# A fused FFT filter and two-layer MoE kernel: tile 0's and 1's squares on ScalarE, the last two filter chunks added on TensorE, weight preparation spread

## What was changed

- The squares of tiles 0 and 1 move from GpSimd to ScalarE. Tile 0's two square tiles are summed over features by two fp32 matmuls directly, without the add and the split on GpSimd. They come one chunk earlier, and so does the square root.
- In chunks 14 and 15 the products are four full-width ones instead of six, not swapped. Step 3 takes both product tiles in two matmuls that accumulate, the second with a row-swapped table loaded for it, so GpSimd adds nothing there.
- On VectorE, tile 0's reciprocal comes before chunk 14's products, and the rest of its normalisation before chunk 15's. On TensorE, `fifth(0)` moves ahead of chunk 15's step 3, and `sums(1)` to just behind `open1(1)`.
- Weight work is spread. The mixes of the last two of six `gv_raw` pairs move from VectorE to GpSimd. The six `dn_low` on VectorE move from two bunches (four and two) to one or two at a time, four of them in steps 2 to 5.
- ScalarE no longer loads the Silu function ahead of time in chunk 14; `root(1)` comes before `silu(0, 0)`.

```diff
@@ -52,6 +52,7 @@
 A11C, A12C, A22C, S3C, S1C, S2C, S4C = range(7)
 B11C, B21C, B22C, T1C, T2C, T3C, T4C = range(7)
+MIX1 = ((S1C, A22C, S3C, ALU.add), (S3C, A11C, S3C, ALU.subtract), (S2C, S1C, A11C, ALU.subtract), (S4C, A12C, S2C, ALU.subtract))
 FACTORS1 = {1: (A11C, B11C), 2: (A12C, B21C), 3: (S4C, B22C), 4: (A22C, T4C), 5: (S1C, T1C), 6: (S2C, T2C), 7: (S3C, T3C)}
 RUN_ORDER = [(0, 0), (1, 0), (0, 1), (1, 1), (2, 0), (2, 1)] + [(s, half) for s in range(3, RUNS) for half in range(HALVES)]
 RUNS_AT = ((3, 4), (5,), (6,), (7,), (8, 9), (10,), (11,), (12, 13), (14,), (15,), (), ())
@@ -157,6 +158,11 @@
         ss_hi = of_xn("ss_hi", [P, 2 * MAX2], F32R, 4 * HB)
         ss_lo = of_xn("ss_lo", [P, 2 * MAX2], F32R, 7 * HB)
         rms = of_xn("rms", [P, 2 * MAX2], F32, 9 * HB)
+        sq1 = at("sq1", [P, HALVES, 2 * MAX2], F32, OFF_H + 8 * KB)
+        rms1 = at("rms1", [P, 2 * MAX2], F32, OFF_ST)
+        ss_hi1 = at("ss_hi1", [P, 2 * MAX2], F32R, OFF_ST + 2 * KB)
+        ss_lo1 = at("ss_lo1", [P, 2 * MAX2], F32R, OFF_ST + 4 * KB)
+        swapped = at("swapped", [P, P], F32, OFF_PR + 6 * KB)
         h = [at(f"h{i}", [P, 2, 2, MAX2], F32, OFF_H + 4 * HB * i) for i in range(3)]
         h_lo = [at(f"h_lo{i}", [P, 2, 2, MAX2], F32R, OFF_H + 4 * HB * i) for i in range(3)]
...
@@ -276,6 +283,18 @@
             return bank[b][:].rearrange("p (u c) -> p u c", u=2)[:, :, 0:w]
+        def rms_of(t):
+            return rms1 if t == 1 else rms[t % 2]
+        def ss_of(t):
+            return (ss_hi1, ss_lo1) if t == 1 else (ss_hi[t % 2], ss_lo[t % 2])
+        def sq_of(t):
+            return sq1 if t == 1 else sq[t % 2]
+        def direct(q):
+            return {ALL - 2: spec, ALL - 1: prod}[q]
         def is0(t, n=0):
             return isinstance(t, int) and t <= n
@@ -329,6 +348,8 @@
                 if q >= 5:
                     load_gv(q - 5)
             load_x(8)
+            for dp in range(2):
+                sp.dma_start(swapped[dp * NR:(dp + 1) * NR], tab[(1 - dp) * NR:(2 - dp) * NR, TB3:TB4]).then_inc(swapped_in, 16)
             store_w(0, 0)
             sp.dma_start(consts[:], small).then_inc(consts_in, 16)
             load_x(9)
@@ -479,6 +500,14 @@
                                               start=(c == 0), stop=(c == 1))
                 mm.then_inc(s2_mm, 1)
+            def step3_direct(q, dp):
+                pe.wait_ge(swapped_in, 32)
+                pe.wait_ge(p_done, 6 * q + 3 * dp + 3)
+                pe.wait_ge(w_done, 2 * q + dp)
+                nc.tensor.matmul(bank[6][:, 0:COLS], tabs[:, TB3:TB4], direct(q)[:, dp, 0], start=True, stop=False)
+                nc.tensor.matmul(bank[6][:, 0:COLS], swapped[:], direct(q)[:, dp, 1], start=False, stop=True).then_inc(s3_mm, 1)
             def step3(q, dp):
                 pe.wait_ge(spec_done, 2 * q + dp + 1)
                 if q or dp:
@@ -492,25 +521,33 @@
                 pe.wait_ge(z_in[s % 2][half], 16 * (s // 2 + 1))
                 if i:
                     pe.wait_ge(y_done, i)
-                if s == 3 and half == 0:
-                    pe.wait_ge(sqrt_done, 1)
+                if s in (2, 3) and half == 0:
+                    pe.wait_ge(sqrt_done, s - 1)
                 for k in range(GROUPS):
                     mm = nc.tensor.matmul(bank[7][:, k * BM:(k + 1) * BM], z_ring[:, s % 2, half, k], s4m,
                                           start=True, stop=True)
                 mm.then_inc(s4_mm, 1)
             def sums(t):
-                b = 7 if t == 0 else 6
-                pe.wait_ge(ssl_done, t + 1)
+                b = 7 if t <= 1 else 6
+                cols = slice(0, 2 * half2(t))
                 if t == 0:
-                    pe.wait_ge(y_done, 5)
-                elif t == 1:
+                    pe.wait_ge(ones_set, 1)
+                    pe.wait_ge(sq_first, 2)
+                    pe.wait_ge(y_done, 4)
+                    nc.tensor.matmul(bank[b][:, cols], ones[:], sq[0][:, 0, cols], start=True, stop=False)
+                    nc.tensor.matmul(bank[b][:, cols], ones[:], sq[0][:, 1, cols], start=False, stop=True).then_inc(sum_mm, 1)
+                    return
+                pe.wait_ge(ssl_done, t)
+                if t == 1:
+                    pe.wait_ge(y_done, 6)
+                elif t == 2:
                     pe.wait_ge(w_done, 2 * ALL)
                 else:
                     pe.wait_ge(sqrt_done, t)
-                cols = slice(0, 2 * half2(t))
-                nc.tensor.matmul(bank[b][:, cols], ones_r[:], ss_hi[t % 2][:, cols], start=True, stop=False)
-                nc.tensor.matmul(bank[b][:, cols], ones_r[:], ss_lo[t % 2][:, cols], start=False, stop=True).then_inc(sum_mm, 1)
+                hi, lo = ss_of(t)
+                nc.tensor.matmul(bank[b][:, cols], ones_r[:], hi[:, cols], start=True, stop=False)
+                nc.tensor.matmul(bank[b][:, cols], ones_r[:], lo[:, cols], start=False, stop=True).then_inc(sum_mm, 1)
             def split_product(acc, hi, lo, xh, xl, first, final, shared=False):
                 nc.tensor.matmul(acc, hi, xh, start=first, stop=False, skip_group_check=shared)
@@ -611,27 +648,26 @@
                 if q == 12:
                     step4(1, 1)
                 if q == 13:
+                    sums(0)
+                if q == 14:
                     step4(2, 0)
                 step3(q - 1, 0)
                 step1(q + 1, 0)
                 step1(q + 1, 1)
-                if q == 14:
-                    sums(0)
                 step3(q - 1, 1)
             step2(ALL - 1)
-            step3(ALL - 2, 0)
-            step3(ALL - 2, 1)
+            step4(2, 1)
+            step3_direct(ALL - 2, 0)
+            step3_direct(ALL - 2, 1)
             open1(0)
-            step3(ALL - 1, 0)
             sixth(0)
-            step3(ALL - 1, 1)
             fifth(0)
-            pe.wait_ge(sqrt_done, 1)
-            step4(2, 1)
+            step3_direct(ALL - 1, 0)
+            step3_direct(ALL - 1, 1)
             open1(1)
+            sums(1)
             seventh(0)
             close1(0)
-            sums(1)
             sixth(1)
             fifth(1)
@@ -754,7 +790,10 @@
             def gv_high(c):
-                a.wait_ge(gv_mixed, 4 * (c // 2 + 1))
+                if c < 8:
+                    a.wait_ge(gv_mixed, 4 * (c // 2 + 1))
+                else:
+                    a.wait_ge(gv_mixed_late, 4 * (c // 2 - 3))
                 if c < 5:
                     a.wait_ge(p_done, 6 * (9, 10, 10, 11, 11)[c])
                 elif c < 9:
@@ -766,10 +805,19 @@
                 cols = slice(2 * j * DIM, 2 * (j + 1) * DIM)
                 nc.scalar.copy(down_hi[:, cols], down_raw[:, cols]).then_inc(dn_hi_done, 1)
+            def square_first(t, k):
+                a.wait_ge(y_done, (4, 6)[t])
+                if t:
+                    a.wait_ge(s1_mm, 2 * (ALL - 1))
+                nc.scalar.activation(sq_of(t)[:, k, 0:2 * half2(t)], y[:, k, ring(t)], ACT.Square).then_inc(sq_first, 1)
             def root(t):
                 a.wait_ge(sum_mm, t + 1)
+                if t == 1:
+                    a.wait_ge(p_done, 6 * (ALL - 2))
                 cols = slice(0, 2 * half2(t))
-                nc.scalar.activation(rms[t % 2][:, cols], bank[7 if t == 0 else 6][:, cols], ACT.Sqrt, bias=eps,
+                nc.scalar.activation(rms_of(t)[:, cols], bank[7 if t <= 1 else 6][:, cols], ACT.Sqrt, bias=eps,
                                      scale=1.0 / DIM).then_inc(sqrt_done, 1)
             def xn_high(t, part):
@@ -851,13 +899,16 @@
                     copy_y(0, 1)
                 if q == 12:
                     copy_y(1, 1)
+                    square_first(0, 0)
                 if q == 13:
+                    root(0)
+                if q == 14:
                     copy_y(2, 0)
                 w_out_copy(q - 1, 0)
+                if q == 12:
+                    square_first(0, 1)
                 u_out(q + 1, 0)
                 u_out(q + 1, 1)
-                if q == 14:
-                    root(0)
                 w_out_copy(q - 1, 1)
                 if q == 10:
                     gv_high(0)
@@ -868,32 +919,35 @@
                     nc.scalar.activation(spare[:, 0:1], ones[:, 0:1], ACT.Sqrt)
                 if q == 12:
                     gv_high(3)
+                if q == 13:
                     gv_high(4)
-                if q == 13:
-                    for j in range(4):
-                        dn_high(j)
+                    dn_high(0)
+                    dn_high(1)
                 if q == 14:
-                    nc.scalar.activation(spare[:, 1:2], ones[:, 0:1], ACT.Silu)
+                    dn_high(2)
+                    dn_high(3)
+                    gv_high(5)
+            copy_y(2, 1)
+            xn_high(0, 0)
             w_out_copy(ALL - 2, 0)
+            xn_high(0, 1)
             w_out_copy(ALL - 2, 1)
-            xn_high(0, 0)
-            xn_high(0, 1)
             xn_high(0, 2)
```

(133 more changed lines are left out.)

## The computation

```python
def _attn_ref(x, filt_r, filt_i):          # x is 2 x 3008 x 256
    X = np.fft.rfft(x, axis=1)
    F = (filt_r + 1j * filt_i)[None, :, :]
    return np.fft.irfft(X * F, n=x.shape[1], axis=1).astype(np.float32)

def _moe_ref(x, w_gate, w_val, w_out, rms_g):   # 6016 tokens, 256 -> 1536 -> 256
    rms = np.sqrt(np.mean(x * x, axis=-1, keepdims=True) + 1e-06)
    xn = x / rms * rms_g
    g = xn @ w_gate
    silu = g * (1.0 / (1.0 + np.exp(-g)))
    return (silu * (xn @ w_val) @ w_out).astype(np.float32)

def _moe2_ref(x, w_in, w_out, s, b):            # 256 -> 2048 -> 256
    r = np.maximum(x @ w_in, 0.0)
    return ((s * (r * r) + b) @ w_out).astype(np.float32)

# reference: _moe2_ref(_moe_ref(_attn_ref(x)))
```

## Baseline

| What | Value |
|---|---|
| Median of 3 runs | 1220.29 us (1218.48 to 1221.23) |
| Profiled execution | 1213.9 us, span 1212.1 us |
| PE busy | 1176.9 us (97%) |
| DVE busy | 937.1 us (77%) |
| ACT busy | 814.8 us (67%) |
| POOL busy | 277.8 us (23%) |
| Granted TensorE clock, mean | 0.992 |

### Its profile

How to read it: one execution, slowest core, us unless ns; L and a number is a source line. 1 busy time by engine, 2 the same in 40 slices (tenths; PEclk the granted TensorE clock), 3 DMA queues, 4 the chain that set the end, 5 groups by cost and what they waited for, 6 DMA issues and landing times.

```text
span 1212.1 us, 22107 instructions
## 1 busy us (share of the span) xinstructions
PE 1176.9 (97%) x7792; PEld 1061.5 (88%) x7792; DVE 937.1 (77%) x1353; ACT 814.8 (67%) x1329; POOL 277.8 (23%) x284
## 2 busy tenths in 40 slices
PE   8986999999999999999999999999999999999997
PEld 5656999999999999999989889999999999999997
DVE  5788978878778787787877667778777778777776
ACT  3475665665656656666565567887788778778776
POOL 7676634433443334432211000000000000000000
PEclk9997999999999999999999999999999999999999
DMA  9862011203112021120000640111011000101100
GB/s 319 258 197 83 23 44 53 89 20 97 45 53 96 36 74 50 48 87 18 1 19 29 275 148 1 36 35 35 1 34 34 17 17 34 34 0 34 36 18 18
DMA packets 37748, 77.06 MB, mean 64 GB/s; under 512 B 3360, under 2 KB 24480, under 8 KB 37024
## 3 DMA queue, kind: packets, MB, share of 16 engines
q1 hardware_dynamic: 37664, 75.95, 18.9%
HBM read 45.79 MB, written 30.15 MB: 63 GB/s over the span
## 4 chain that ended last, share of the span: by engine, by line
PE 88%; DVE 4%; issue 3%; POOL 2%; ACT 1%; DMA 1%; SPq 0%; DVEq 0%; ACTq 0%; POOLq 0%
PE bank L516 21%; PE bank L518 21%; PE bank L517 21%; PE bank L714 6%; PE bank L713 6%; PE bank L712 6%; PE bank L498 2%; PE bank L465 1%; PE bank L486 1%; PE bank L476 1%; DVE h L1138 1%; DVE h_lo L1143 1%; POOL gv_lo L1346 1%; POOL spec L1339 1%; DMA f<-filt 1%
## 5 line engine op out<-in xcount | busy, mean ns | idle before, releaser
L516 PE MATMUL bank<-xn_hi,gv_hi 128*128 128x250 f32 (+1 forms) x1008 | 286.5, 284 | 3.8 <-DVE xn_lo L1104 2.6
L517 PE MATMUL bank<-xn_lo,gv_hi 128*128 128x250 f32 (+1 forms) x1008 | 283.3, 281 | 0.0
L518 PE MATMUL bank<-xn_hi,gv_lo 128*128 128x250 f32 (+1 forms) x1008 | 282.4, 280 | 0.0
L935 ACT CAST rt_hi<-right 128x750 fp32r<-128x750 f32 (+1 forms) x192 | 177.5, 930 | 82.5 <-DVE right L1203 53.2
L1211 DVE TENSOR_TENSOR rt_lo<-right,rt_hi 128x750 fp32r<-128x750 f32 (+1 forms) x192 | 204.6, 1072 | 25.9 <-ACT rt_hi L935 22.6
L516 PEld LDWEIGHTS bank<-xn_hi,gv_hi 128*128 128x128 f32 x1008 | 191.8, 190 | 12.9 <-issue 3.8
L517 PEld LDWEIGHTS bank<-xn_lo,gv_hi 128*128 128x128 f32 x1008 | 192.1, 191 | 8.0 <-issue 0.6
L518 PEld LDWEIGHTS bank<-xn_hi,gv_lo 128*128 128x128 f32 x1008 | 192.5, 191 | 0.0
L714 PE MATMUL bank<-rt_hi,out_both 128*128 128x250 f32 (+1 forms) x672 | 187.9, 280 | 0.0
L713 PE MATMUL bank<-rt_lo,out_both 128*128 128x250 f32 (+1 forms) x672 | 187.1, 278 | 0.0
L827 ACT CAST h_hi<-h 128x500 fp32r<-128x500 f32 (+1 forms) x144 | 88.4, 614 | 144.1 <-DVE h L1131 90.9
(11 more groups left out here) (109 smaller groups left out, 2178.1 us busy)
## 6 DMA issues: line engine op xcount, KB each, us to landing
out_both<-wrec SPq DMA_DIRECT2D x8, 896.0 KB, 8.4
x_ring<-x SPq DMA_DIRECT2D x16, 384.0 KB, 7.7
f<-filt SPq DMA_DIRECT2D x8, 768.0 KB, 10.0
by_j<-w_b SPq DMA_DIRECT2D x4, 1536.0 KB, 6.3
z_ring<-by_j SPq DMA_DIRECT2D x32, 192.0 KB, 4.1
mid<-staged SPq DMA_DIRECT2D x20, 250.0 KB, 2.4
yin<-mid SPq DMA_DIRECT2D x10, 500.0 KB, 3.7
out<-staged SPq DMA_DIRECT2D x20, 250.0 KB, 2.1
```

The lines of the kernel that those rows point to most:

```text
L516: nc.tensor.matmul(acc, hi, xh, start=first, stop=False, skip_group_check=shared)
L517: nc.tensor.matmul(acc, hi, xl, start=False, stop=False, skip_group_check=shared)
L518: return nc.tensor.matmul(acc, lo, xh, start=False, stop=final, skip_group_check=shared)
L935: nc.scalar.copy(rt_hi[p % 2][:, a0:a1, 0:h], right[p % 2][:, a0 + 1:a1 + 1, 0:h]).then_inc((rh1_done, rh2_done)[part], 1)
```

## Timing with the edit

Faster: a run takes 0.61% less time than it did.

The changed kernel took 1210.28 us (median of 4, 1209.25 to 1212.59) against 1220.12 us before (median of 4, 1218.48 to 1221.23). The ratio on record is 0.9939 with a 95% interval of 0.992 to 0.9958. Run again later it took 1208.17 us (median of 5) against 1216.27 us, a ratio of 0.994 (0.9921 to 0.996). They take fast executions only, which leaves out one of 2329.25 us among the ten of the kernel with the weight work alone.

The account below looks back on a forecast made before the run. TensorE was taken to bound the kernel almost everywhere (busy 97% of the span), except 90 to 120 us, which is VectorE's. The sum was 1220.3 - 9.5 + 1.5 = 1212.3 us, range 1207 to 1216.5 us.

Parts of the forecast that it names:

- The front part: Between 90 and 120 us: the wait for chunk 15's products nearly gone, some clock kept, 5 to 6 us.
- The form of the products: Chunks 14 and 15: forecast before its own run, direct instead of swapped products worth 1 to 2 us.
- two products fewer for each half chunk: Chunks 14 and 15: the change drops two products and the GpSimd add for each half chunk; no separate size.
- The weight part: Ahead of the first down projection: taking 5.53 us of low parts and 3.51 us of mixes away gives another 4 us.
- What is given back: Steps 2 to 5: four low parts return at 1.4 us each on a nearly full VectorE, costing 1 to 2 us.
- The clock: Between 90 and 120 us: clock of 0.67, 0.82 and 0.66 slows matmuls; some regained within the 5 to 6 us.
- the wait of 2.59 us for tile 0's tokens: First of two TensorE waits: stays roughly as is, because about 2 us of added work makes TensorE arrive later.
- The 3.31 us reciprocal: On VectorE: taken out of the chain between the two TensorE waits by doing it a chunk earlier.
- The wait of 4.45 us for the sum of chunk 15's products: Second of two TensorE waits: goes nearly whole, with some clock kept, 5 to 6 us.
- The way to no gain that I had named: VectorE limits after 120 us, low parts cost 5.5 us, fp32 matmuls and squares delay chunks 12 to 15 by 4: 1220.5 us.
- the 9.5 - 1.5 = 8.0 us of the prediction: Whole forecast: 9.5 us gained up to the first down projection, 1.5 us returned by low parts in steps 2 to 5.

Follow-up runs that it names:

- the kernel with the weight work alone: Kernel before with the last two pairs mixed on GpSimd and the down weights' low parts spread, nothing else: 1216.62 us, ratio 0.9992.
- the kernel before with the added loads: Kernel before plus two loads of the swapped table behind the ninth input load, which nothing reads: 1216.08 us in one execution.

## Looking back

### Why the prediction was right

I had predicted 1212.3 us; the kernel took 1210.28 us (ratio 0.9939, interval 0.992 to 0.9958). The main cause of the gain is that VectorE, at the end of the front, has less work to do ahead of the results that TensorE waits for. From the start of VectorE's products of chunk 13 to the first down projection the kernel before takes 44.6 us and the changed one 35.1 us in both of its traces, 9.4 us less before rounding. Of these, 4.1 us are lost again when the weight work alone goes back to VectorE, and 2.8 to 3.2 us when the products of the last two chunks alone do. If these parts add, 2.1 to 2.6 us are left for the squares on ScalarE, the early reciprocal and TensorE's new order, none of which was tested by itself. When tile 0's result is copied out, 8.0 us of the 9.4 are left (97.4 against 89.4 us).

**The front part, expected at 5 to 6 us, is worth 5.3 us.** With the weight work put back on VectorE and the rest of the change kept, the distance to the first down projection was 39.2 us against 44.6 us. The form of the products carries about half of it. With the swapped products and the GpSimd add put back and all else kept, it was 37.9 to 38.3 us in two runs, 2.8 to 3.2 us longer than with the whole change, more than the 1 to 2 us that I had given it. Part of this is indirect: behind the add, GpSimd's weight mixes run while VectorE mixes and splits tile 0's tokens, which takes 6.3 instead of 2.6 us. I had also counted two products fewer for each half chunk; it is one (three become two).

**The weight part, expected at 4 us, is worth 4.1 us on top of the front part, but 2.9 us alone.** The kernel with the weight work spread and nothing else took 0.9992 of the time of before (0.998 to 1.0004), and copied tile 0 out only 1.0 us earlier, where the weight work on top of the rest brings 2.6 us there. In that kernel GpSimd mixes weights while VectorE normalises tile 0 (88.15 to 92.02 us), two token mixes on VectorE take 1.70 instead of 0.76 us, and the wait for the tokens grew from 2.59 to 3.94 us.

**What is given back, expected at 1 to 2 us, is 1.4 us.** That is 9.4 us of gain at the first down projection less 8.0 us at tile 0's copy. It comes with the spread weight work: with that put back on VectorE, the 5.3 us of the front part are whole at tile 0's copy. VectorE's timeline of the changed kernel around 130 us shows how.

```profile
127.23 1.62 DVE L1203 TENSOR_TENSOR h<-h,c 128x508 f32<-128x508 f32 x1
128.78 1.64 DVE L1131 TENSOR_TENSOR down_lo<-down_raw,down_hi 128x512 fp32r<-128x512 f32 x1
...
130.34 0.73 DVE L1146 SCALAR_TENSOR_TENSOR y<-y,consts,rms 128x500 f32<-128x500 f32 x1
130.99 0.67 DVE L1208 TENSOR_TENSOR h_lo<-h,h_hi 128x508 fp32r<-128x508 f32 x1
```

The `h_lo` at 130.99 frees the down projection, and a spread `down_lo` of 1.64 us stands ahead of it. TensorE's timeline has the waits that follow:

```profile
131.76 0.47 PE L553 MATMUL bank<-h_hi,down_hi 128*128 128x508 f32 x1 [0.93 <-issue]
141.92 0.47 PE L553 MATMUL bank<-h_hi,down_hi 128*128 128x508 f32 x1 [1.25 <-issue]
```

With a third of 0.89 us at 160.20 us the projections wait for 3.1 us up to tile 0's copy, against 1.6 us in the kernel before (0.67 and 0.88 us); the difference of 1.5 us accounts for the 1.4 us given back.

**The clock, which I had counted as a part of the gain, is worth nothing measurable in the kernel before.** I had written that the low granted clock (0.67, 0.82 and 0.66 in the three tens behind 90 us) slows the stretch, and that some of it would be won. With the waits of the kernel before filled by idle matmuls the clock was full there, and the first down projection still started at 119.45 us instead of 119.46; the kernel took 0.9994 of the time (0.998 to 1.0009). A slow TensorE only used up time in which it would have waited for VectorE. With less VectorE work in the way this need not hold: of the two traces with the products put back, the one with a granted clock of 0.84 and 0.87 between 100 and 120 us has the first down projection 0.4 us later by distance than the one with a clock of 1.00. The two also differ by the added loads, so this is a hint and not a test. The Trainium skill, "TensorE: Matmul & The Clock Gate", section "What's actually happening", gives 1.2 GHz as the clock behind idleness and 2.4 GHz when busy. The traces agree: the same 254-column matmuls come every 0.12 us at full clock and every 0.21 us behind the idle stretch before chunk 15's step 3.

**Where TensorE's waits went.** I had expected the wait of 2.59 us for tile 0's tokens to stay roughly as it was, since TensorE gets there later. This step did not hold: the wait is gone. Counted from chunk 13, TensorE is through with the work ahead of it 2.1 us later (16.2 against 14.1 us), as expected, but VectorE also has the first low half of the tokens ready 1.3 us earlier (15.25 against 16.54 us). The 3.31 us reciprocal, which stands ahead of these tokens and not between the two waits, as I had put it, now starts 6.2 us earlier by that count. The opening starts at 91.27 us in the trace with an equal start, against 91.59 us. The two fp32 sums account for some of that work. In the changed kernel's timeline they are

```profile
78.06 1.12 PE L538 MATMUL bank<-sq,ones 128*128 128x508 f32 x2
79.01 1.01 PE L539 MATMUL bank<-sq,ones 128*128 128x508 f32 x2
79.86 0.81 PE L515 MATMUL bank<-spec,tabs 128*128 128x384 f32 x2
```

1.80 us from their start to the next instruction, where the split sums took 0.55 us (83.76 to 84.31 us). The wait of 4.45 us for the sum of chunk 15's products went whole, but a new one of 1.59 us came between the opening and the sixth product. ScalarE copies the opening's result only behind tile 1's squares, which the change had put there:

```profile
96.18 1.12 ACT L813 ACTIVATE sq<-y 128x500 f32<-128x500 f32 x2
97.21 0.57 ACT L844 COPY h<-bank 128x508 f32<-128x508 f32 x1
```

That order was not tried the other way round; the 1.12 us is an upper bound of what it costs.

**The way to no gain that I had named did not come about.** It needed the spread low parts to cost their whole 5.5 us and the fp32 matmuls and squares to delay the last chunks by 4 us; 1.4 us were given back, and TensorE's opening was not late.

**What the prediction left out.** Two executions of the changed kernel differed by 3.1 us at the same instruction of chunk 13 (75.08 and 78.17 us), because the first filter chunk came 1.6 us later. So the two first traces alone (copy of tile 0 at 172.3 and 167.6 us) show only 4.7 us; from equal starts it is 7.8 us, which is the 9.5 - 1.5 = 8.0 us of the prediction within 0.2 us, and near the 8.1 us between the medians of the second comparison (1216.27 and 1208.17 us). The sum was right though two of its reasons, the first wait and the clock, were not; there the agreement is partly luck. The 9.8 us between the first medians is not explained further; its ratio's interval, 0.992 to 0.9958, includes 7.8 of 1220 us (0.9936).

### What to carry to other kernels

Look for the instruction that frees the waiting engine, and read what stands ahead of it in its own queue: here that was 5.5 us of weight splitting and 3.5 us of mixing, most of which nothing needed yet. When you move work to another engine, look at what runs beside it in its new place: the same four rows on VectorE took 2.6 us, and 6.3 us while GpSimd mixed weights. Before taking a low clock for the cause, fill the idle time with work that nobody reads; if the next result still comes at the same moment, the clock cost nothing. Compare traces by the distance from a common instruction behind the start: it repeated within 0.3 us in the two kernels traced twice, while whole times of one kernel spread by up to 6.6 us.

### What the hardware showed

- VectorE's subtraction of two SBUF operands into `down_lo` (128 x 512, fp32) took 0.68 us at 147.65 us, with GpSimd idle, and 1.65 us at 137.95 us, while GpSimd worked, in one trace of the changed kernel. The Trainium skill, "GPSIMD Engine Reference", section "Specifications", says that GpSimd's SBUF interfaces are shared with VectorE and contended by VectorE instructions with two SBUF inputs; the traces agree. So work moved from VectorE to GpSimd is not free for VectorE: in the kernel with only the weight work moved, the wait for VectorE's tokens grew by 1.35 us.
- A late load at the start can cost more than its lateness. In the changed kernel's first trace TensorE sat idle for 2.21 us ahead of 16.56 us, and behind that its granted clock was 0.64 from 16 to 20 us; in the second the idle time was 0.39 us and the clock stayed full. The 1.6 us of lateness became 3.1 us at chunk 13. From there to chunk 13 the chain of work that ended last runs through TensorE, unlike the stretch at 90 us. In the kernel before with the added loads the chunk came 0.8 us late, the clock stayed full and chunk 13 was 0.7 us late.
- Single stretches of low clock came far from the change and not in every execution: 0.83 between 610 and 620 us in the second trace of the kernel before, and none there in the first.
